# Attention and mixture of experts in one kernel: the second batch's keys loaded by pairs of heads, the first means copied from a strip, and the third scores between the halves of the means

## What was changed

The loads of the second batch's keys are cut from three 256 KB transfers for each half into twelve transfers of 64 KB, one for each pair of heads and tile of 128 rows, with a semaphore for each half and pair. The first pair of the first half is asked for ahead of the second strips, the other three pairs behind them. `vsum` holds only the second batch's means; GpSimd copies those of the first batch out of strip 0 of `vw[0]`, and ScalarE's copy to `vsum` is gone. The scores of unit 2 are computed between the two halves of `mean_first` and no longer behind the transposed probabilities of unit 0.

```diff
-            def load_k(b, half, tiles=range(KJ)):
+            def load_k(half, tiles):
                 for j in tiles:
                     rows = slice((half * KJ + j) * P, (half * KJ + j + 1) * P)
-                    sp.dma_start(k_nat[b][:, half, j], k[b, :, rows, :].rearrange("h p d -> p h d")).then_inc(k_loaded[b][half], 16)
+                    sp.dma_start(k_nat[0][:, half, j], k[0, :, rows, :].rearrange("h p d -> p h d")).then_inc(k_loaded[half], 16)
+
+            def load_k_second(half, pairs):
+                for pr in pairs:
+                    heads = slice(2 * pr, 2 * pr + 2)
+                    for j in range(KJ):
+                        rows = slice((half * KJ + j) * P, (half * KJ + j + 1) * P)
+                        sp.dma_start(k_nat[1][:, half, j, heads],
+                                     k[1, heads, rows, :].rearrange("h p d -> p h d")).then_inc(k_second_loaded[half][pr], 16)
...
             load_strips(0)
             load_q(2)
-            load_k(1, 0)
+            load_k_second(0, [0])
             load_strips(1)
+            load_k_second(0, range(1, PAIRS))
...
                 load_strips(t)
                 if t == 2:
-                    load_k(1, 1)
+                    load_k_second(1, range(PAIRS))
...
             def spread_vsum(t):
 
                 b, i = divmod(t, QT)
-                pool.wait_ge(vsum_copied, b + 1)
+                if b == 0:
+                    pool.wait_ge(vsum_spread, 1)
+                    pool.wait_ge(vsum_ready, 2)
+                    means = vw[0][0:NSUM, 0, :, 0:D]
+                else:
+                    pool.wait_ge(vsum_copied, 1)
+                    means = vsum[:]
                 for s in (2 * i, 2 * i + 1):
-                    nc.gpsimd.tensor_copy(vw[b][0:NSUM, s, :, 0:D], vsum[:, b]).then_inc(vsum_ready, 1)
+                    nc.gpsimd.tensor_copy(vw[b][0:NSUM, s, :, 0:D], means).then_inc(vsum_ready, 1)
                     pool.wait_ge(vsum_ready, b * STRIPS + s + 1)
...
-                if n == 0:
-                    act.wait_ge(vsum_ready, 2)
-                    for i in range(4):
-                        last = nc.scalar.copy(vsum[:, 0, i * MG:(i + 1) * MG], vsum_ps[i])
-                    last.then_inc(vsum_copied, 1)
...
             def transpose_k(m):
                 b, half, pr = piece(m)
-                pe.wait_ge(k_loaded[b][half], 16 * KJ)
+                pe.wait_ge(k_second_loaded[half][pr] if b else k_loaded[half], 16 * KJ)
...
                 if t == 2:
-                    pe.wait_ge(vsum_copied, 1)
+                    pe.wait_ge(vsum_ready, 2)
+                    pe.wait_ge(vsum_spread, 1)
...
             scores(0)
             scores(1)
-            mean_first()
+            mean_first(0)
+            scores(2)
+            mean_first(1)
 
             for n in range(UNITS):
...
-                if n + 2 < UNITS:
+                if 0 < n < UNITS - 2:
                     scores(n + 2)
```

More of the change, by code:

```diff
@@ L185, in build @@
         q_nat = att("q_nat", [P, QT, H, D])
-        vsum = att("vsum", [NSUM, B, H, D])
+        vsum = att("vsum", [NSUM, H, D])
         ksum_one = att("ksum_one", [P, B * PAIRS, NSUM])
@@ L278, in build @@
         routing_consts = sem("routing_consts")
-        k_loaded = [[sem(f"k_loaded{b}{half}") for half in range(2)] for b in range(B)]
+        k_loaded = [sem(f"k_loaded{half}") for half in range(2)]
+        k_second_loaded = [[sem(f"k_second_loaded{half}{pr}") for pr in range(PAIRS)] for half in range(2)]
         vn_loaded = [sem(f"vn_loaded{half}") for half in range(2)]
@@ L411, in load_v_rows @@
                 sp.dma_start(v_rows[:], v[1].rearrange("h (p j) d -> p h (j d)", j=V_ROWS)).then_inc(v_rows_loaded, 16)
-            load_k(0, 0, [0, 2])
-            load_k(0, 1, [0])
+            load_k(0, [0, 2])
+            load_k(1, [0])
             load_q(0)
@@ L838, in load_k @@
                 rows = slice((half * KJ + j) * P, (half * KJ + j + 1) * P)
-                act.dma_start(k_nat[0][:, half, j], k[0, :, rows, :].rearrange("h p d -> p h d")).then_inc(k_loaded[0][half], 16)
+                act.dma_start(k_nat[0][:, half, j], k[0, :, rows, :].rearrange("h p d -> p h d")).then_inc(k_loaded[half], 16)
             def copy_kt(m):
@@ L1172, in spread_first, with copy_vsum @@
                 last.then_inc(vsum_ready, 2)
-            def copy_vsum(b):
-                dve.wait_ge(vsum_done, b + 1)
+            def copy_vsum():
+                dve.wait_ge(vsum_done, B)
                 for i in range(4):
-                    last = nc.vector.tensor_copy(vsum[:, b, i * MG:(i + 1) * MG], vsum_ps[i])
+                    last = nc.vector.tensor_copy(vsum[:, i * MG:(i + 1) * MG], vsum_ps[i])
                 last.then_inc(vsum_copied, 1)
@@ L1405, in _ @@
                 if n == MEAN_STEP:
-                    copy_vsum(1)
+                    copy_vsum()
                 if n == ROUTE_STEP - 1:
@@ L1604, in transpose_k, with mean_first @@
                 last.then_inc(kt_transposed, 1)
[L1606 to L1611, removed]
+            def mean_first(half):
+                if half == 0:
+                    pe.wait_ge(avg_ready, 1)
+                    pe.wait_ge(ksum_maxed, 2 * PAIRS)
+                    pe.wait_ge(q_ready, 2)
+                pe.wait_ge(vn_loaded[half], 16)
+                for j in range(half * QT // 2, (half + 1) * QT // 2):
                     for i in range(4):
@@ L1614, in mean_first @@
                                   start=(j == 0), stop=(j == QT - 1))
-                last.then_inc(vsum_done, 1)
+                if half == 1:
+                    last.then_inc(vsum_done, 1)
             def mean_second():
@@ L1636, in transpose_q @@
                 if 2 * t - 3 > MEAN_STEP:
-                    pe.wait_ge(vsum_copied, B)
+                    pe.wait_ge(vsum_copied, 1)
                 for pr in range(PAIRS):
```

## What the kernel has to compute

```python
def _attn_ref(q, k, v):                      # q, k, v: (2, 8, 768, 64)
    k_sum = k.reshape(B, H, nb, 32, D).max(axis=3)
    v_sum = v.reshape(B, H, nb, 32, D).mean(axis=3)
    scores_l = scale * (q @ k.T), kept where |row - column| < 16
    scores_s = scale * (q @ k_sum.T) + log(32)
    a = softmax(concatenate([scores_l, scores_s]))
    return a @ concatenate([v, v_sum])

x = attn_out as 1536 rows of 512
x = _moe_ref(x, w_gate, w1, w2)              # 8 experts, the best one of each row, width 1024
return leaky(x @ w_in, 0.01) @ w_out         # width 2048
```

## Where the time went without the edit

| | |
|---|---|
| median of 3 | 524.94 us (524.56 to 524.96) |
| profiled execution, its own time | 524.57 us |
| its span | 522.8 us |
| TensorE matmul busy | 503.5 us, 96% |
| TensorE weight load busy | 417.8 us, 80% |
| VectorE busy | 264.3 us, 51% |
| ScalarE busy | 240.2 us, 46% |
| GpSimd busy | 102.0 us, 20% |
| mean granted TensorE clock | 0.999 |
| DMA, from 0 to 62 us | 13.45 MB, 217 GB/s, 35823 of 39288 packets under 512 B |

### Its profile

One profiled execution on the slowest core, in us unless ns is written; L12 is line 12 of the kernel. 1 busy time (PEld: TensorE's weight loads), 2 busy tenths in 40 slices (PEclk: granted clock), 3 DMA queues, 4 the chain that ended last, 5 costly groups with the idle time before them and its releaser, 6 DMA issues.

```text
span 522.8 us, 9200 instructions
## 1 busy us (share of the span) xinstructions
PE 503.5 (96%) x3231; PEld 417.8 (80%) x3232; DVE 264.3 (51%) x530; ACT 240.2 (46%) x509; POOL 102.0 (20%) x174
## 2 busy tenths in 40 slices
PE   6699999899999999999999999999999999999996
PEld 5577877798888888888788888888888888888885
DVE  2778788474344340462264267446327735723731
ACT  4678678632444341443264256236335704633510
POOL 6144502734060201001400000240000014000011
PEclk9999999999999999999999999999999999999999
DMA  9999986506647521523246403250640523040001
GB/s 194 233 224 215 223 193 235 196 0 211 234 66 259 201 103 42 181 71 130 69 153 233 158 11 108 95 200 0 241 160 0 178 71 152 3 157 0 0 20 60
DMA packets 74145, 69.04 MB, mean 132 GB/s; under 512 B 47232, under 2 KB 49280, under 8 KB 74112
## 3 DMA queue, kind: packets, MB, share of 16 engines
q1 hardware_dynamic: 64128, 54.16, 36.1%
q0 software_dynamic: 3584, 10.50, 6.3%
q10 hardware_dynamic: 6400, 3.94, 2.8%
HBM read 58.62 MB, written 9.97 MB: 131 GB/s over the span
## 4 chain that ended last, share of the span: by engine, by line
PE 78%; DVE 1%; issue 0%; POOLq 0%; ACT 0%
PE psum L1873 12%; PE psum L1871 12%; PE psum L1872 12%; PE psum L1796 12%; PE psum L1798 12%; PE psum L1797 11%; PE psum L1735 2%; PE psum L1858 1%; PE psum L1849 1%; PE psum L1850 1%; PE psum L1860 1%; PE psum L1851 1%; PE psum L1859 1%; PE psum L1838 0%; DVE hot_row L1318 0%
## 5 line engine op out<-in xcount | busy, mean ns | idle before, releaser
L1796 PE MATMUL psum<-xT_hi,w_hi 128*128 128x512 f32 (+1 forms) x288 | 111.1, 386 | 0.5 <-issue 0.5
L1798 PE MATMUL psum<-xT_hi,w_lo 128*128 128x512 f32 (+1 forms) x288 | 110.4, 383 | 0.0
L1797 PE MATMUL psum<-xT_lo,w_hi 128*128 128x512 f32 (+1 forms) x288 | 110.3, 383 | 0.0
L1871 PE MATMUL psum<-w_hi,h_hi 128*128 128x512 f32 x280 | 109.9, 393 | 0.0
L1873 PE MATMUL psum<-w_hi,h_lo 128*128 128x512 f32 x280 | 109.0, 389 | 0.0
L1872 PE MATMUL psum<-w_lo,h_hi 128*128 128x512 f32 x280 | 109.0, 389 | 0.0
L1443 DVE TENSOR_TENSOR h_full<-psum,h_small 128x512 f32<-128x512 f32 x48 | 33.2, 692 | 75.1 <-ACT h_small L962 75.1
L962 ACT ACTIVATE h_small<-psum 128x512 f32<-128x512 f32 x48 | 28.7, 598 | 88.8 <-PE psum L1798 88.8
L1796 PEld LDWEIGHTS psum<-xT_hi,w_hi 128*128 128x128 f32 x288 | 54.1, 188 | 10.9 <-issue 0.9
L1797 PEld LDWEIGHTS psum<-xT_lo,w_hi 128*128 128x128 f32 x288 | 54.1, 188 | 10.0
L1798 PEld LDWEIGHTS psum<-xT_hi,w_lo 128*128 128x128 f32 x288 | 54.1, 188 | 10.0
(11 more groups left out here) (241 smaller groups left out, 591.5 us busy)
## 6 DMA issues: line engine op xcount, KB each, us to landing
w_raw<-in_moe_w_in SPq DMA_DIRECT2D x12, 1024.0 KB, 5.8
w_raw<-in_moe_w_out SPq DMA_DIRECT2D x6, 2048.0 KB, 8.3
w_raw<-in_moe_w SPq DMA_DIRECT2D x6, 1024.0 KB, 8.1
w_raw<-in_moe_w SPq DMA_DIRECT2D x3, 2048.0 KB, 9.7
x_rows_sb<-y_rows SPq DMA_DIRECT2D x12, 256.5 KB, 8.1
q_nat<-in_q SPq DMA_DIRECT2D x12, 256.0 KB, 7.1
x_rows<-x_cur ACTq DMA_DIRECT2D x12, 256.0 KB, 4.8
vw_first<-in_v SPq DMA_DIRECT2D x10, 192.0 KB, 5.5
```

The costliest lines, as they stand in the source:

```text
L1796: mm(h, w1_hi[:, c, cols], xT_hi[:, c, 0:n], start=(c == 0), stop=False)
L1797: mm(h, w1_hi[:, c, cols], xT_lo[:, c, 0:n], start=False, stop=False)
L1798: last = mm(h, w1_lo[:, c, cols], xT_hi[:, c, 0:n], start=False, stop=(c == KD - 1))
L1871: mm(y_ps[s % 2], h_hi[:, c, rows], w2_hi[:, c, :], start=(c == 0), stop=False)
```

## A guess before measuring

The prediction took TensorE, busy for 96% of the span, to bound the kernel. It summed -0.17 us kept and +0.35 us of issue cost to about +0.2 us, no measurable change: 525.0 us, range 523.3 to 526.8 us.

## On the chip

The edit cost 0.57% of the run time.

| | before | after |
|---|---|---|
| median | 525.74 us (42 runs) | 529.00 us (42 runs) |
| ratio | | 1.0057, 95% interval 1.0043 to 1.0072 |
| span of the profiled execution | 522.8 us | 525.4 us |
| TensorE matmul busy | 503.5 us | 506.2 us |
| mean granted TensorE clock | 0.999 | 0.993 |

The changed kernel is slower, by 3.0 us at that ratio. The two profiled executions differ by 2.6 us. These are lines of the page of the changed kernel; the third is the granted clock in 40 slices of the span.

What follows compares the result with a forecast made beforehand.

Steps and rivals of the forecast that it cites:

- TensorE runs ahead by 1.5 us at 28 us: First 28 us: removing waits of 0.2, 0.73 and 0.58 us should put TensorE about 1.5 us ahead.
- The earlier copies and moved scores bring little of their own: Removing ScalarE's means copy gains about 0.2 us; moved third scores, their softmax still behind VectorE's spreading, bring nothing more.
- The gain ends at the fifth query tile: At 37.41 us: the tile lands no earlier, so TensorE keeps only 0.17 us; the 1.5 us become a longer wait.
- Eighteen added issues at 0.01 to 0.03 us, 0.2 to 0.5 us in all: SyncE's queue before fifth query tile: each issue's fixed cost, 0.01 to 0.03 us, delays it 0.2 to 0.5 us.
- strongest way to a slower kernel: Each of eighteen issues costs 0.1 us on the queue, delaying fifth query tile 1.8 us: 526.6 us; chance of slower 0.25.

## Afterwards

### Why the prediction was wrong

The forecast was no measurable change, 525.0 us with a range to 526.8; the kernel took 529.0 us beside 525.74, at a ratio of 1.0057 (1.0043 to 1.0072).

**The main cause.** Cutting the second batch's key loads into four adds eighteen issues to SyncE's queue, and an issue costs 0.47 us however small it is. All eighteen stand ahead of the load of the fifth query tile, which is therefore issued at 35.1 us instead of 31.8 and lands at about 39.1 instead of 37.3. The same issues make the gate weights and the fourth query tile late, and behind those two waits TensorE ran at half clock. It came to the fifth tile at 39.6 instead of 37.4, some 0.5 us after it had landed, so in this trace the half clock set that moment and the load alone would have set nearly the same one. TensorE, which bounds the kernel from there to the end, does not catch up. Cutting only the second half's loads (nine issues added, with the gate weights and the fourth tile in time) took the kernel from 525.75 to 528.52 us and held TensorE 2.82 us at that tile. The kernel before with nothing but the cut loads took 528.38 us, ratio 1.0058. With whole loads and the other two edits kept, it took 525.75 us, ratio 0.9998.

**"TensorE runs ahead by 1.5 us at 28 us": right, and somewhat small.** The waits for the keys and the second strips disappeared, and TensorE was 1.83 us ahead (26.45 instead of 28.28 at the fourth transposed probabilities).

**"The earlier copies and moved scores bring little of their own": right.** With the key loads whole, these edits put TensorE 0.44 us ahead at 24 us, about twice the 0.2 us expected, and left the time where it was, within 0.3%.

**"The gain ends at the fifth query tile": right as a limit, but not the first one.** With the new order and only three issues more, TensorE waited 0.72 us for that tile and started it at 37.15, beside 37.41 before. In the changed kernel it waited earlier, 0.67 us for the gate weights and 0.77 us for the fourth query tile at 28 to 31 us. The prediction looked only at loads that were waited for before. These two had been in time for a TensorE that came later; now they were issued later (25.4 and 25.9 us instead of 23.4 and 24.3) and wanted sooner.

**"Eighteen added issues at 0.01 to 0.03 us, 0.2 to 0.5 us in all": the step that failed.** They moved the fifth tile's issue by 3.25 us, and the chain of issues from 16 us on by 3.5 us, 0.19 us for each; with nine added in one row it was 3.6 us, 0.40 us for each. The estimate was drawn from two strips of 192 KB issued in 1.82 us, which says only that the fixed part of an issue is at most 0.91 us; the rest assumed that time goes with packets. The trace before already had the counter-example: a 256 KB query tile issued in 0.51 us, with four times the packets of the new 64 KB transfers. When issue time follows from a full queue, shorter transfers cost nothing more; these fell below the fixed part. At 256 KB an issue took 1.81 us at the median and covered its fixed part, while 64 KB at the 232 GB/s seen before last 0.28 us (an estimate from those two numbers) and do not cover 0.47 us. So the queue, which the prediction took to be full behind the tile, ran short of work: 131 GB/s at 34 to 36 us. The prediction's strongest way to a slower kernel was this mechanism at 0.1 us an issue, 526.6 us; the price was a half to a quarter of what the issues cost here.

The Trainium skill, on the page "DMA: Bandwidth & Descriptors", section "Issuing engines are not separate DMA queues", calls the sequencer's time to initiate a DMA usually small relative to the DMA itself. Beside the 2.9 us (median) from issue to landing of a 64 KB transfer, the 0.47 us of its issue is small and the trace agrees. In a row of issues what counts is the time for which one transfer occupies the engines, and beside the 0.28 us estimated above it is not small. The section of that page on why a DMA increments its semaphore by 16 says that each engine taking part ends with a descriptor for the semaphore. The packet counts agree: 288 more for eighteen added transfers, which is 16 each, and 144 more for nine. That these packets are not the cost is argued, from DMA moving less and not more per microsecond.

**The half clock: not foreseen.** Behind the two waits TensorE's clock was at 1.2 GHz from about 30 to 37 us, and a group of four transposes took 1.11 us instead of 0.65. The page "TensorE: Matmul & The Clock Gate" of the Trainium skill, section "HAM oscillation — how this bites in real kernels", describes waits for DMA between matmuls that throttle the engine again; the trace agrees, here behind two waits of 0.67 and 0.77 us. Yet the half clock is not simply added to the loss. With the gate weights and the fourth tile loaded ahead, the clock stayed at full, TensorE waited 3.88 us for the fifth tile and started it at 39.61, as late as with the half clock (39.58), and the kernel took 529.8 us. With the two waits in part filled by spare transposes, the clock stayed at full until 40 us, TensorE waited 3.65 us for the fifth tile, and the kernel took 532.8 us; there the tile's load was issued 2.03 us later than in the changed kernel, for a reason that is not shown. In both runs the clock fell at the long wait. A late tile and a slow TensorE cover each other; where they come one after the other, as in the run with nine added issues, the wait moved the fifth tile by 2.88 us and the slow stretch behind it the sixth by another 1.39 us.

**What stays open.** No run had the late tile with a full clock throughout, so the changed kernel's 3.0 us is not split between the two. Why the new order with three added issues measured 526.9 us, with an interval from no change to half a per cent slower, is not explained; its profiled execution was the fastest of ten, with a span of 522.3 us. So a small cost of the new order itself is not excluded. It is not needed for the loss: the run with nine added issues kept the old order.

### What to carry to other kernels

Price a load split by its issues as well as by its bytes. Look up the shortest issue in the trace (0.43 to 0.51 us here, at 64 KB as at 256 KB), multiply by the issues ahead of the next load that is wanted, and compare with the time in which the queue moves those bytes; where the issues take longer, a split delays everything behind it, as here. When a change lets the bounding engine run ahead, list the loads it will meet next with the time of issue and of need of each, those not waited for so far included: the gain ends at the first that comes late. And a new wait on TensorE can cost more than its length, since a stretch at half clock may follow.

### What the runs showed of the hardware that was not expected

- SyncE's issues of loads from HBM had nearly the same least time at every size: 0.47 us for 64 KB (twelve in 6.25 us), 0.43 us for 256 KB as the first load of the kernel, 0.47 us for the 16 KB of the gate weights.
- TensorE's clock fell to 1.2 GHz behind waits of 0.67 and 0.77 us within 28.0 to 30.5 us, although the busy share from 24 to 28 us had been 3.95 of 4 us. Before, TensorE idled more from 24 to 28 us (2.69 us busy of 4, with waits of 0.73 and 0.58 us), and with the key loads whole and the other edits kept more still (2.31 us busy of 4, with waits of 1.13 and 0.56 us); in both it kept 2.4 GHz. So the length of the waits alone did not decide.
